# Block-causal attention with two gated layers on one core: the last 64 keys through full-height value products

**Profiler page.** The page is one execution under the profiler, slowest core; times in us unless marked ns, Lnnn a source line. Parts: engine busy times, 40 slices in busy tenths (PEclk is TensorE's granted clock), DMA queues, the critical chain, the costliest instruction groups (busy, mean ns, idle before and its releaser), DMA issues.

```text
span 935.7 us, 15608 instructions
## 1 busy us (share of the span) xinstructions
PE 905.7 (97%) x5645; PEld 840.3 (90%) x5645; DVE 512.5 (55%) x1079; ACT 524.0 (56%) x1047; POOL 195.8 (21%) x203
## 2 busy tenths in 40 slices
PE   7877899999999999999999999999999999999997
PEld 6666799999999999999999998999999899998996
DVE  4566775454544535443111488676576576576564
ACT  4657765454454444442322488666566566666664
POOL 5434442442424333321344000000000000000000
PEclk8989999999999999999999999999999999999999
DMA  5777432433224332220601330200200200200000
GB/s 130 202 194 190 104 76 72 97 77 90 68 66 111 78 87 68 65 59 14 206 27 34 108 132 1 68 1 1 68 0 0 67 0 0 67 0 0 35 1 34
DMA packets 63030, 63.07 MB, mean 67 GB/s; under 512 B 28865, under 2 KB 45537, under 8 KB 62970
## 3 DMA queue, kind: packets, MB, share of 16 engines
q1 hardware_dynamic: 62826, 62.21, 24.0%
q10 hardware_dynamic: 144, 0.07, 0.0%
HBM read 38.34 MB, written 9.51 MB: 51 GB/s over the span
## 4 chain that ended last, share of the span: by engine, by line
PE 83%; DVE 4%; ACT 4%; DMA 4%; SPq 2%; issue 2%; POOL 2%; POOLq 0%; ACTq 0%
PE M_ps L582 8%; PE M_ps L583 8%; PE M_ps L584 8%; PE S_ps L664 4%; PE S_ps L663 4%; PE S_ps L662 4%; PE O_ps L640 3%; PE O_ps L638 3%; PE O_ps L639 3%; PE M_ps L640 3%; PE M_ps L638 3%; PE M_ps L639 3%; PE M_ps L592 3%; PE O_ps L560 3%; PE M_ps L594 3%; PE M_ps L593 3%
## 5 line engine op out<-in xcount | busy, mean ns | idle before, releaser
L582 PE MATMUL M_ps<-x,w_h 128*128 128x288 f32 x576 | 171.0, 297 | 0.0
L583 PE MATMUL M_ps<-x,w_l 128*128 128x288 f32 x576 | 169.6, 294 | 0.0
L584 PE MATMUL M_ps<-x,w_h 128*128 128x288 f32 x576 | 169.6, 294 | 0.0
L884 ACT ACTIVATE pt_h<-T_ps 128x448 fp32r<-128x448 f32 (+2 forms) x128 | 64.3, 502 | 101.5 <-PE T_ps L543 101.0
L695 DVE TENSOR_REDUCE neg_max<-S_ps 128x1 f32<-128x448 f32 (+4 forms) x160 | 69.3, 483 | 76.0 <-PE S_ps L507 76.0
L582 PEld LDWEIGHTS M_ps<-x,w_h 128*128 128x128 f32 x576 | 108.1, 188 | 0.7
L583 PEld LDWEIGHTS M_ps<-x,w_l 128*128 128x128 f32 x576 | 108.1, 188 | 0.0
L584 PEld LDWEIGHTS M_ps<-x,w_h 128*128 128x128 f32 x576 | 108.1, 188 | 0.0
L964 ACT ACTIVATE away<-rest 128x384 f32<-128x384 f32 x96 | 50.5, 526 | 99.0 <-DVE rest L801 99.0
L708 DVE TENSOR_TENSOR pt_l<-T_ps,pt_h 128x448 fp32r<-128x448 f32 (+2 forms) x128 | 70.9, 556 | 47.5 <-ACT T_ps L885 44.9
L664 PE MATMUL S_ps<-w_s,g_l 128*128 128x512 f32 x192 | 76.2, 397 | 0.0
(11 more groups left out here) (101 smaller groups left out, 2281.0 us busy)
## 6 DMA issues: line engine op xcount, KB each, us to landing
qk_hl<-qk_hm SPq DMA_DIRECT2D x32, 288.0 KB, 3.8
qk_raw<-qT SPq DMA_DIRECT2D x32, 144.0 KB, 3.3
qk_raw<-kT SPq DMA_DIRECT2D x32, 144.0 KB, 3.4
qk_hl<-qk_hm SPq DMA_DIRECT2D x32, 144.0 KB, 2.3
w_raw<-w SPq DMA_DIRECT2D x18, 256.0 KB, 3.5
inv_b<-inv_d SPq DMA_DIRECT2D x32, 144.0 KB, 3.1
y_d<-y_out SPq DMA_DIRECT2D x32, 144.0 KB, 1.8
y_raw<-y_d SPq DMA_DIRECT2D x6, 768.0 KB, 4.6
```

Of the source, the lines that this page charges most:

```text
L582: mm(o, w_h, x_h, start=k == 0, stop=False)
L583: mm(o, w_l, x_h, start=False, stop=False)
L584: last = mm(o, w_h, x_l, start=False, stop=k == KM - 1)
```

**Starting point.**

- median of 3 executions: 936.68 us (936.26 to 940.04)
- the profiled execution, its own time: 937.47 us
- its span in the trace: 935.7 us, mean granted clock 0.993
- PE busy: 905.7 us (97%), 5645 matmuls
- PEld busy: 840.3 us (90%)
- DVE, ACT, POOL busy: 55%, 56%, 21%

**Reference program.**

```
scores = scale * q @ k.T                      # B, H, S, D = 4, 8, 576, 64
scores = where(pos_i // 64 >= pos_j // 64, scores, -1e9)
attn   = exp(scores - rowmax); attn /= rowsum + 1e-9
x      = (attn @ v), heads side by side       # 2304 tokens x 512
h      = max(x @ w1, x @ w2, x @ w3) @ w_out  # 768 columns inside, 512 out
g      = (h @ w_in) * cos(h @ w_in)           # 2048 columns
out    = g @ w_out2                           # 512 columns
```

**Modification.** The value products of the last key tile contract over all 128 rows instead of 64. For this its rows 64 to 127 of the ones column are set to 0 on POOL at the start (the v rows there are zero already), which adds one memset and one count to `ZEROED`. The turned scores of the last key tile take 64 columns of weights, not 128, so that rows 64 to 127 of that part of `T_ps` keep what the bank held. Step `s4` begins at column 192, so its 576 columns go as 320 + 256. On PE, step `s0` stands in front of `vD`.

```diff
-S_AT = {1: BANK, 2: BANK + SEEN[1], 3: 0, 0: SEEN[3], 4: 0}
+S_AT = {1: BANK, 2: BANK + SEEN[1], 3: 0, 0: SEEN[3], 4: BANK - SEEN[2]}

-PE_PERIOD = ["vA", "vB", "vC", "s1", "vD", "s0", "x1", "fill", "x2", "G1", "s4", "x3", "fill", "fill", "x4", "G3", "m", "G2"]
+PE_PERIOD = ["vA", "vB", "vC", "s1", "s0", "vD", "x1", "fill", "x2", "G1", "s4", "x3", "fill", "fill", "x4", "G3", "m", "G2"]

-ZEROED = 7
+ZEROED = 8

@@ turned_scores
                 for j, q0, m in runs:
-                    keys, o = slice(P * j, P * (j + 1)), T_ps[:, at:at + m]
+                    keys, o = slice(P * j, P * j + KEYS[j]), T_ps[0:KEYS[j], at:at + m]
@@ values
-                    r, v_t, o = KEYS[j], v_s[:, n % 2, j, :], O_AT + q0
+                    v_t, o = v_s[:, n % 2, j, :], O_AT + q0
                     first, end = i in (3, 4), i in (0, 6)
-                    high, low = (pt[0:r, PT_AT[i]:PT_AT[i] + m] for pt in (pt_h, pt_l))
-                    mm(O_ps[0:D + 1, o:o + m], v_t[0:r, 0:D + 1], high, start=first, stop=False)
-                    mm(O_ps[0:D, o:o + m], v_t[0:r, D + 1:], high, start=False, stop=False)
-                    last = mm(O_ps[0:D + 1, o:o + m], v_t[0:r, 0:D + 1], low, start=False, stop=end)
+                    high, low = (pt[:, PT_AT[i]:PT_AT[i] + m] for pt in (pt_h, pt_l))
+                    mm(O_ps[0:D + 1, o:o + m], v_t[:, 0:D + 1], high, start=first, stop=False)
+                    mm(O_ps[0:D, o:o + m], v_t[:, D + 1:], high, start=False, stop=False)
+                    last = mm(O_ps[0:D + 1, o:o + m], v_t[:, 0:D + 1], low, start=False, stop=end)
@@ gpsimd, at the start
-            pool.wait_ge(rows_zero, ZEROED - 2)
+            pool.wait_ge(rows_zero, ZEROED - 3)
             M(k_lh[:, :, S:].bitcast(F32), 0.0).then_inc(rows_zero, 1)
             M(v_s[:, :, :, D:D + 1].bitcast(F32), 1.0).then_inc(rows_zero, 1)
+            pool.wait_ge(rows_zero, ZEROED - 1)
+            M(v_s[KEYS[4]:P, :, 4, D:D + 1].bitcast(F32), 0.0).then_inc(rows_zero, 1)
             pool.wait_ge(rows_zero, ZEROED)
```

**Predicted.** PE was taken to bound the kernel from 106 us to 432 us, waits the early part. 5.7 + 1.1 + 1.5 + 1.0 + 0.2 = 9.5 us off 937.47 gave 928.0, median 927.2 us; range 922.5 to 931.5.

**Effect.** Change in run time: -0.97%.

| | before | changed |
|---|---|---|
| median | 936.95 us (936.26 to 940.04, 5 runs) | 928.67 us (925.54 to 930.57, 5 runs) |
| ratio, 95% interval | | 0.9903 [0.9874, 0.9931] |
| profiled execution, span | 937.47 us, 935.7 us | 925.54 us, 923.7 us |

A forecast was written before the change was run, and what follows sets the result against it.

The forecast's parts named there:

- Part 1: Dense part, value products of the last key tile: 128 rows leave no change of height; 22 x 0.26 = 5.7 us.
- Part 2: x3: a 64-wide weight load cuts the first 64-column step from 0.11 to 0.06 us; 22 heads, 1.1 us.
- Part 3: s4 as 320 + 256 columns: both pieces cover a 128-wide load; 0.07 us, heads 11 to 31, 1.5 us.
- Part 4: s0 in front of vD: narrower load follows; 1.0 us over 20 dense heads, 0.2 us once early.
- Sum of the dense part: From the end of vD of head 9 to that of head 31: 9.3 us shorter, still without a wait.
- The early part gains nothing: Early heads: PE waits on a ring outside the edits, so gain taken as 0; bounds 0 and 6.3 us.
- The chain in the earlier trace rows: Early part: vD, POOL's split, SP's copy, reciprocals' DMA, DVE, low part of x4, PE; one turn 9.7 us.
- Slack of DVE, and the start: Low part of x4 keeps over 2.5 us; added memset, 0.12 us while SP is busy, costs 0, at most 0.2.

The follow-up runs named there:

- rows_only: Kernel before with only the value products of the last key tile on 128 rows, and the memset for it: 930.90 us, ratio 0.9934.
- alternate: Changed kernel with the first and third value product of the last key tile on 64 rows, the second on 128: 937.81 us, one execution.
- rows96: Changed kernel with the value products of the last key tile on 96 rows instead of 128: 926.13 us, one execution.
- order_only: Kernel before with only s0 put in front of vD on PE: 934.95 us, ratio 0.9980.
- width_only: Kernel before with only 64 columns of weights in the last two products of x3: 936.32 us, ratio 0.9994.
- light_copies: Changed kernel with less data in two DMAs a head (q and k copy, loads of v), same issues: 925.95 us, ratio 0.9872.
- s4_only: Kernel before with only the tile of s4 beginning at column 192, so 320 + 256 columns: 935.30 us, ratio 0.9977.
- after_again: Changed kernel, unaltered, measured and profiled a second time: 927.69 us, ratio 0.9893.
- inv_first: Changed kernel with inv_in second in SP's list, in front of copy and copy_q: 929.44 us, ratio 0.9905.
- x4_inv_sum_first: Changed kernel with x4 before norm and inv on DVE, and inv_in and sum before copy_q on SP: 931.82 us, ratio 0.9928.
- x4_first: Changed kernel with the low part of x4 in front of norm and inv in DVE's list: 932.93 us, ratio 0.9943.
- inv_sum_first: Changed kernel with inv_in and the sums' DMA in front of copy_q in SP's list: 929.74 us, ratio 0.9924.

**Why the prediction was right.**

927.2 was forecast, 928.67 and 927.69 are the medians of two series, and the range held both. That it came so close in the total is partly luck: the dense part gained 0.5 us more than forecast, and the early part, taken as unchanged, varies by more than that from one execution to the next.

**Part 1**, 5.7 us: 5.84 alone. The cause that was put down to the height is shown by rows_only and alternate, and narrowed by rows96 to the 64-row form. The price of a change was taken as 0.13; it is 0.13 in rows_only, 0.11 behind `s0` (order_only against the changed kernel) and 0.115 in alternate.

**Part 2**, 1.1 us: 1.17. **Part 3**, 1.5 us: 1.63.

**Part 4**, 1.0 + 0.2 us: 2.01 alone, but only about 1.2 beside part 1. This 1.2 was not measured by itself; it is what 9.85 leaves when 5.84, 1.17 and 1.63 are taken off. The 1.0 for the dense part was about right for the change as it stands and too small for the edit by itself. The 0.2 of the early part can't be told from its scatter.

**Sum of the dense part**: 9.3 forecast, 9.85 and 9.83 measured. The short steps of the value products cost 0.05 to 0.06 us. The Trainium skill, "TensorE: Matmul & The Clock Gate", section "Back-to-back issue gap", gives 81 ns per matmul of 128 columns as the sustained figure; by it the forecast would have been 7.1 us, over 2 us too small. The Trainium skill, "TensorEngine Tiling (Array Packing)", section "Tiling Modes", has the array drained at every change of the mode. The trace agrees for 64 rows, 0.26 us for two changes, and shows nothing of it for 64 columns of weights, where the stretch in width_only got shorter by 0.05 us.

**The early part gains nothing**: right in its size, 83.6 and 85.9 us against 84.0, and in that the waits stayed. Its reason was half right. The chain in the earlier trace rows exists, but it is not the one thing that sets the pace: without POOL and the copy in it, or with `x4` taken out from behind the reciprocals, the early part is as long or longer. What sets it is left open. Shown is that each edit only moved the waits to other places, that a fifth less DMA traffic gave 0.6 us, less than the early part's own scatter, and that PE's clock has a share in it (last section).

**Slack of DVE, and the start**: no wait appeared in the dense part. The added memset ran from 4.42 to 4.52 us, while SP was busy until 5.14, and SP's first copy on the chip began at 5.27 us against 5.26 before: it costs nothing, as forecast.

**What to carry to other kernels.**

In a stream that keeps the matrix engine full, look at the distance between starts around every product of unusual shape. Use the full height of the array with zeros in the rest, rather than a product on 64 rows between others: two changes cost 0.26 us here, the zeros nothing. In these traces a matmul of 64 columns took as long as the next weight load let it, 0.11 us before weights 128 wide and 0.05 to 0.06 before weights 64 or 65 wide. So cut a tile into even pieces, follow a short one by narrow weights, and load only the columns that hold something.

When a part is paced by waits, taking one wait away shows the next; count on a gain there only after a run has shown it. And compare the granted clock before you compare two such parts.

**What the runs showed that was not expected.**

**The first head and the clock.** In the first 20 us the mean granted clock took one of two values. In four profiles (before, rows_only, width_only, light_copies) it was 0.83, and the end of `vD` of head 0 came at 21.8 to 22.2 us. In the other ten it was 0.91, and it came at 20.7 to 21.5 us. Rows of the busy time by stretch, before:

```profile
0.00:20.00 20.00, 15.02 (x53) 11.93 (x54) 9.86 (x23) 8.34 (x15) 11.65 (x19) 0.83 0.55 126
```

and the changed kernel:

```profile
0.00:20.00 20.00, 14.98 (x65) 11.72 (x66) 10.06 (x23) 9.09 (x15) 11.77 (x20) 0.91 0.54 126
```

s4_only and width_only, each one small edit away from the kernel before, are 1.0 us apart there. So about 1 of the 12.0 us between the first two profiles goes with the clock at the start and is no merit of the change. Why it is one or the other was not tried.

**The clock in the early part.** Behind head 0 the granted clock differs too. Rows of the busy time by stretch, the changed kernel and then after_again, the same kernel:

```profile
21.00:105.00 84.00, 60.96 (x393) 49.06 (x392) 53.34 (x118) 57.92 (x116) 37.58 (x37) 0.98 0.68 182
21.00:105.00 84.00, 63.95 (x384) 51.65 (x382) 50.82 (x112) 55.95 (x111) 36.88 (x36) 0.92 0.70 182
```

At the mean clock of 0.92 PE is busy for 3 us more and gets through nine matmuls fewer, and from head 0 to head 9 this execution took 2.3 us longer. In this stretch the mean is 0.86 in inv_first and x4_inv_sum_first, the two with the longest early parts (90.7 and 89.8 us), 0.90 in x4_first, and 0.96 or 0.98 in all the others (83.0 to 85.9 us). In inv_first PE stood still for 3.11 us up to 71.5 us, and right behind that the clock is 0.50, which is 1.2 GHz:

```profile
72.00:76.00 4.00, 4.00 (x17) 3.42 (x15) 2.43 (x7) 2.36 (x5) 3.23 (x4) 0.50 0.68 187
```

So a part of what the edits of the early part lost goes with a lower clock behind longer single waits. How much of the 90.7 and 89.8 us that is, no run separates, and the clock is not all of it: inv_sum_first took 85.9 us at 0.96.

**Only 64 rows.** That 96 rows between 128 are free, and 64 are not, was not expected: the prediction spoke of any change of the height, and rows96 was run with a second theory by which 96 rows would cost as much.
